# Second MLP: products of two weight chunks in a row in place of one

## What was changed

TensorE's loop over chunks goes in steps of RUN = 2: first the first-layer products of two chunks, then (in the first group) the two projections that belong to them, then the second-layer products of the two chunks before. The programs of the other engines, the buffers and all products are as before.

```diff
@@ -40,6 +40,8 @@
+RUN = 2
...
@@ -1121,18 +1123,21 @@
                     project(2 * (t - 2) + r // 5, PJ_PARTS[r - 3][1], PJ_PARTS[r - 3][2])
 
             for g in range(NG):
-                for f in range(NF2):
+                for f in range(0, NF2, RUN):
                     j = NF2 * g + f
-                    hidden2(j, g, f)
-                    if g == 0 and f == 1:
+                    for i in range(RUN):
+                        hidden2(j + i, g, f + i)
+                    if g == 0 and f == 0:
                         transpose_ln(NT - 1, 0)
                         transpose_ln(NT - 1, 1)
                     if g == 0 and 2 <= f < 2 + NC:
-                        project(NPJ - NC + f - 2, 0, 24)
-                    if f >= 2:
-                        output(j - 2, g, f - 2)
-                    elif g >= 1:
-                        output(j - 2, g - 1, NF2 + f - 2)
+                        for i in range(RUN):
+                            project(NPJ - NC + f + i - 2, 0, 24)
+                    for i in range(RUN):
+                        if f >= RUN:
+                            output(j + i - RUN, g, f + i - RUN)
+                        elif g >= 1:
+                            output(j + i - RUN, g - 1, NF2 + f + i - RUN)
             last_outputs()
 
         @block.vector
```

## What the kernel has to compute

```
...
def _moe_ref(x, w_in, w_out, g_ln):          # x: 2304 x 512, d_ff 1024
    h = x @ w_in
    ...                                      # h * softmax(h), then a layer norm with g_ln
    return (ln @ w_out)

def _moe2_ref(x, w_in, w_out):               # x: 2304 x 512, d_ff 2048
    h = x @ w_in
    relu6 = np.clip(h + 3.0, 0.0, 6.0)
    g = h * relu6 / 6.0
    return (g @ w_out)

def reference(q, k, v, s, ...):              # 4 x 8 heads x 576 tokens x 64
    x = attention(q, k, v, s)                # scores/8 + min(-(cum_q - cum_k), 0), causal, softmax
    return _moe2_ref(_moe_ref(x, ...), ...)
```

## The kernel as it stood

| | |
|---|---|
| time, median of 3 | 844.77 us |
| the profiled execution's own time | 843.93 us |
| its span | 841.7 us |
| TensorE busy (matmul) | 814.5 us, 97% |
| VectorE busy | 425.8 us, 51% |
| ScalarE busy | 396.0 us, 47% |
| GpSimd busy | 289.9 us, 34% |
| TensorE's share of the chain that ended last | 89% |
| mean granted TensorE clock | 0.996 |

### One profiled run, no edit

The page is one execution under the profiler, slowest core; times in us unless marked ns, Lnnn a source line. Parts: engine busy times, 40 slices in busy tenths (PEclk is TensorE's granted clock), DMA queues, the critical chain, the costliest instruction groups (busy, mean ns, idle before and its releaser), DMA issues.

```text
span 841.7 us, 13645 instructions
## 1 busy us (share of the span) xinstructions
PE 814.5 (97%) x4834; PEld 737.3 (88%) x4834; DVE 425.8 (51%) x1034; ACT 396.0 (47%) x873; POOL 289.9 (34%) x414
## 2 busy tenths in 40 slices
PE   9987999999999999999999999999999999999998
PEld 8866898889889989888899999999999999999996
DVE  7777778777677787765542322222322222222222
ACT  5776777666766776653332523222322222222222
POOL 3655578665565776622853510000000000000000
PEclk9998999999999999999999999999999999999999
DMA  8643445443433534404022101001000001000000
GB/s 285 223 128 102 142 135 162 117 143 116 130 111 103 138 115 132 114 1 150 30 72 87 64 0 38 1 1 39 1 1 37 1 1 38 1 1 27 11 1 38
DMA packets 39858, 63.95 MB, mean 76 GB/s; under 512 B 4656, under 2 KB 22064, under 8 KB 39792
## 3 DMA queue, kind: packets, MB, share of 16 engines
q1 hardware_dynamic: 39792, 63.08, 23.7%
HBM read 58.27 MB, written 4.79 MB: 75 GB/s over the span
## 4 chain that ended last, share of the span: by engine, by line
PE 89%; DVE 4%; ACT 4%; issue 2%; POOL 0%; DVEq 0%; POOLq 0%; ACTq 0%
PE psum L1033 11%; PE psum L993 11%; PE psum L1057 8%; PE psum L1055 8%; PE psum L1056 8%; PE psum L1073 8%; PE psum L1074 8%; PE psum L1072 8%; PE psum L960 6%; PE psum L927 5%; PE psum L910 2%; PE psum L911 2%; PE psum L1012 2%; ACT prob L1387 2%; PE psum L956 1%
## 5 line engine op out<-in xcount | busy, mean ns | idle before, releaser
L1339 DVE SCALAR_TENSOR_TENSOR act<-act,psum 128x384 f32<-128x384 f32 x96 | 53.2, 554 | 283.6 <-ACT act L1499 283.6
L1499 ACT ACTIVATE act<-psum,three 128x384 f32<-128x384 f32 x96 | 55.9, 582 | 284.1 <-PE psum L1057 284.1
L1057 PE MATMUL psum<-x_hi,w_lo 128*128 128x384 f32 x384 | 129.5, 337 | 0.0
L1055 PE MATMUL psum<-x_hi,w_hi 128*128 128x384 f32 x384 | 129.4, 337 | 0.0
L1056 PE MATMUL psum<-x_lo,w_hi 128*128 128x384 f32 x384 | 129.0, 336 | 0.0
L1074 PE MATMUL psum<-w_hi,g_lo 128*128 128x512 f32 x282 | 111.5, 396 | 0.0
L1073 PE MATMUL psum<-w_lo,g_hi 128*128 128x512 f32 x282 | 111.4, 395 | 0.0
L1072 PE MATMUL psum<-w_hi,g_hi 128*128 128x512 f32 x282 | 109.7, 389 | 0.0
L1409 ACT ACTIVATE p_hi<-psum 128x384 fp32r<-128x384 f32 (+1 forms) x112 | 54.7, 503 | 83.1 <-PE psum L927 51.3
L1387 ACT ACTIVATE prob<-prob,nmax 128x128 f32<-128x128 f32 (+4 forms) x144 | 83.4, 580 | 18.9 <-DVE nmax L1183 18.0
L1201 DVE TENSOR_TENSOR p_lo<-psum,p_hi 128x384 fp32r<-128x384 f32 (+1 forms) x112 | 62.8, 573 | 47.1 <-ACT p_hi L1409 46.5
(11 more groups left out here) (119 smaller groups left out, 1813.3 us busy)
## 6 DMA issues: line engine op xcount, KB each, us to landing
qk_raw<-qk SPq DMA_DIRECT2D x32, 480.0 KB, 3.4
bias<-cum_dram SPq DMA_DIRECT2D x80, 128.0 KB, 3.5
v_raw<-v_rows SPq DMA_DIRECT2D x32, 160.0 KB, 2.3
bias_tail<-cum_dram SPq DMA_DIRECT2D x32, 144.0 KB, 4.0
qk_raw<-qk SPq DMA_DIRECT2D x16, 256.0 KB, 2.6
w_raw<-w_in SPq DMA_DIRECT2D x16, 256.0 KB, 3.3
w_raw<-w_out SPq DMA_DIRECT2D x16, 256.0 KB, 4.1
out<-out_sb SPq DMA_DIRECT2D x5, 768.0 KB, 3.6
```

Of the source, the lines that this page charges most:

```text
L1055: pe.matmul(ps, w2_hi[f][:, cols], xh, start=(c_ == 0), stop=False)
L1057: last = pe.matmul(ps, w2_lo[f][:, cols], xh, start=False, stop=(c_ == NC - 1))
L1499: sc.activation(act[f % 2][:, :], bank(f % 4, GW), ACT.Relu, bias=three[:, 0:1]).then_inc(relu2_done, 1)
```

## Expected

The prediction took TensorE, already fed, to bound the second MLP. Its terms, -1.5 - 0.2 + 1.5 = about -0.2 us, put 844.8 us at 844.6 us, 8 times in 10 between 843.0 and 846.6 us.

## On the chip

About level: a run takes 0.23% less time than it did.

| | before | after |
|---|---|---|
| time, median of 13 | 844.45 us | 842.71 us (842.22 to 844.70) |
| ratio | | 0.9977, 95% interval 0.9969 to 0.9985 |
| span of the profiled execution | 841.7 us | 840.6 us |
| first matmul of the second MLP | 423.35 us | 423.82 us |
| last matmul starts | 838.29 us | 837.13 us |

The kernel is 1.7 us faster, 0.23%. The second MLP, the only part that the change touches, accounts for 1.63 us of it. The part ahead of it began 0.47 us later in this execution than in that of before; nothing was changed there, and so the two spans differ by less (1.1 us) than the medians.

The account below looks back on a forecast made before the run.

Parts of the forecast that it names:

- the cost of changing between blocks: TensorE, second MLP: fewer turns between second-layer and first-layer products would save 1.5 us in all.
- the first-layer side: First-layer blocks behind second-layer ones: 48 of 96 turns go, 0.02 us each, about 1.0 us saved.
- the second-layer side: Second-layer blocks behind first-layer ones: perhaps half a microsecond more saved, an estimate.
- The two stalls: First token group: the second projection of each pair waits for VectorE's copy, 0.75 us each, 1.5 us added.
- The wait for lnT_lo: Ahead of the first late projection: this wait goes behind two first-layer blocks, 0.2 us saved.
- nothing else would move: Second MLP: gate work and weight splits stay in time, and the 0.6 us wait at the end stays.
- The wait of 0.6 us for the last g_lo: End of the second MLP: the 0.6 us wait before the last products was to stay.
- The rival forecast of a new wait in each token group: No saving at the turns, a second wait of 0.5 us per token group: 849 us; slower by over 0.2%: 0.14.

## Afterwards

### Why the prediction was wrong

**The cause, measured.** The gain comes from TensorE changing less often between matmuls of 384 columns (a first-layer block is 12 of them) and of 512 columns (a second-layer block is 9). Behind each such change the next matmuls start a few nanoseconds further apart on the mean: a first-layer block took 2.106 us behind a second-layer one and 2.080 us behind another first-layer one; a second-layer block 2.081 us behind a first-layer one and 2.040 us behind its like. Going in twos takes away some 46 pairs of changes, 46 x 0.067 = 3.1 us. Two new waits, in the first token group, give back about 1.6 us. The kernel went from 844.45 to 842.71 us. With the second-layer matmuls cut to 384 columns, the same reordering made the second MLP 1.43 us slower (362.91 to 364.34 us) instead of 1.63 us faster, and no block paid for a change of kind. With blocks of four chunks in five of the six groups the kernel took 840.02 us against 844.96 us.

**A draw was forecast, 844.6 us with a range from 843.0 to 846.6 us.** The time was 842.71 us, faster by more than its interval and 0.3 us under the range. The sum had the right terms with the right signs, and one of them was too small by 1.6 us, the cost of changing between blocks. The rest of the miss, 0.3 us, is the start: the forecast counted from 844.77 us, the median of three runs, and the median of 13 is 844.45.

**Step that failed: the cost of changing between blocks.** The prediction put 1.5 us on it. It took 0.02 us a turn, 1.0 us in all, on the first-layer side, from one reading of 2.10 against 2.08 us, and "perhaps half a microsecond more" on the second-layer side, "from nothing better than the same rows". The two sides measured 3.1 us. The first-layer side is 0.026 us, 46 x 0.026 = 1.2 us. The second-layer side is 0.041 us, 46 x 0.041 = 1.9 us, nearly four times what was written down, and that is 1.4 us of the 1.6. The trace of before held the number. The 18 last matmuls of the kernel are all of the second layer and stand behind each other:

```profile
835.79 0.40 PE L1085 MATMUL psum<-w_hi,g_hi 128*128 128x512 f32 x1
...
837.84 0.39 PE L1085 MATMUL psum<-w_hi,g_hi 128*128 128x512 f32 x1
```

Nine of them took 837.84 - 835.79 = 2.05 us, where a second-layer block behind first-layer products took 2.08 us. Only the first-layer side was measured, and the larger side was guessed.

**The two stalls were right.** The last four projections of the first MLP share one PSUM bank, and the change puts them in two pairs, the second of each waiting for VectorE's copy of the first. The prediction put 0.75 us on each wait, 1.5 us in all, with 0.1 us of that an allowance that it read from no row. The second of a pair started 0.89 us behind the matmul before it, where 0.12 is usual: 0.77 us late. The four projections took 13.16 us in pairs against 11.56 us before, 1.60 us more. With the projections put back one at a time the kernel took 841.29 us, and the second MLP was 1.35 us shorter; two pairs of changes and a wait of 0.13 us had come back with them.

**The wait for lnT_lo was read from the wrong line.** The prediction took 0.2 us off for the wait of the first late projection for lnT_lo, since two first-layer blocks would stand ahead of it. The line of 0.2 us that it named is a wait at 404.92 us, in the first MLP, and is still there after the change. There was a wait ahead of the late projection too, and it went for the reason given:

```profile
429.27 1.28 DVE L1281 TENSOR_TENSOR lnT_lo<-psum,lnT_hi 128x512 fp32r<-128x512 f32 x2
...
430.31 0.34 PE L1057 MATMUL psum<-x_hi,w_lo 128*128 128x384 f32 x1
430.61 0.39 PE L1033 MATMUL psum<-lnT_hi,w_out_hi 128*128 128x256 f32 x1
```

The distance ahead of the projection was 0.30 us before and is 0.17 us after: 0.13 us. The step was right, and that its size nearly agreed was luck.

**That nothing else would move was right.** The wait of 0.6 us for the last g_lo stayed at 0.6 us. It and the two waits of the projections are all that the trace after lists for TensorE from 425 us on: no other second-layer block waits for the gate, and no first-layer block for its weights. The rival forecast of a new wait in each token group came to nothing.

**How the pages bear on it.** The Trainium skill, page "Perfetto Trace Analysis", section "Identifying the Most-Contended Engine", says that the busy share of matmuls is no good measure of how close a kernel is to the most that TensorE can do, since pipelined instructions look smaller in the trace. The traces agree: between 460 and 830 us the matmul row is busy for 370.00 of 370 us before and after, but 1857 matmuls are recorded there before and 1873 after. The Trainium skill, page "TensorE: Matmul & The Clock Gate", section "Back-to-back issue gap", gives the distance of isolated matmuls of N columns, at the full clock, as N / 2.4 + 2.5 ns, which is an estimate of 162.5 ns for 384 columns and 215.8 ns for 512. The undisturbed distances here are 173.3 and 226.7 ns, so the measurement decides: about 11 ns a matmul more than the page. The Trainium skill, same page and section, also says that weight loads and matmuls together set the spacing in a real stream; no run here separates the two.

**What stays open.** That the slowdown goes when both kinds have 384 columns is shown; why two widths slow each other is not, and no run gave both kinds 512 columns. It lasts 9 matmuls in a second-layer block and 6 in a first-layer one. With first-layer blocks cut into 6 and 6 matmuls and second-layer blocks into 3 and 6, which doubled the changes, the kernel lost only 0.6 us where a fixed price for each change would have cost 2.8 us: the 6 first-layer matmuls behind 6 wide ones took 1.044 us and those behind 3 wide ones 1.062 us, against 1.040 us undisturbed. No run explains that difference, so 0.067 us for a pair of changes holds for blocks of 12 and 9 matmuls or whole multiples of them.

### What to carry to other kernels

A matmul busy share of 100%, as here before and after, hides how densely matmuls are issued. Take the distance between starts for each kind of block, behind its like and behind the other kind, on both sides, and average over many blocks: a reading with two decimals has an error of 0.01 us, too coarse for 0.026 and 0.041 us, and 46 times their sum was the result here. Here it paid to group matmuls of the same width (columns of the moving operand): in twos with the buffers as they were, and more in fours with four buffers of g_hi and g_lo. When grouping, look for work with a single PSUM bank that the grouping puts next to itself; in this kernel it took back half of the gain.

### What the runs showed of the hardware

- Matmuls of 384 and of 512 columns in long runs of one width start 173.3 and 226.7 ns apart, at a granted clock of 1.00. Behind a change between the two widths up to nine distances differ, and are larger by 0.041 us in all for nine wide matmuls and by 0.026 us for twelve narrow ones. With both kinds at 384 columns no such thing is seen at any change between them. Behind 24 matmuls of 256 columns, nine of 512 took 0.028 us more and nine of 384 took 0.007 us more than undisturbed.
- Less work of ScalarE and VectorE beside the matmuls had no effect on their spacing, in one run: with 103.12 us of VectorE work cut to 38.80 us and 107.46 us of ScalarE work to 53.01 us, the blocks took 2.106 and 2.081 us in both.
- Two accumulations of 24 matmuls in one PSUM bank, one behind the other, with a VectorE copy of 0.42 us between, put 436.67 - 435.78 = 0.89 us between their neighbouring starts, where 0.12 us is usual.
